# Wider loads of x, more buffers for the first stage's output, and the last v chunks in z's place

### Which function is being tuned?

```python
X = np.fft.rfft(x, axis=1)
y = np.fft.irfft(X * (filt_r + 1j * filt_i)[None], n=3072, axis=1)   # x: 8 x 3072 x 256
x = y.reshape(24576, 256)
logits = x @ w_gate                                # 8 experts
expert_idx = argmax(logits); gate_w = softmax(logits)[expert_idx]
# the first 768 tokens of each expert are kept, the others give rows of zeros
h = relu(disp @ w1[e])                             # 768x256 @ 256x1024
out[i] = gate_w[i] * (h @ w2[e])[pos[i]]           # 768x1024 @ 1024x256
```

### What does the change do?

Each chunk of x is still loaded by two DMAs of 512 KB, but each of them now writes one of the two halves k over all 128 partitions, instead of both halves over 64 partitions. Chunks 3 to 5 of stage A's output went to `v_in` for the first batch and shared `t_out` with chunks 0 to 2 for the others; now they go to `v_in` for the second batch too, and to `y` for the third, and the first rows written to `y` wait for those stores. In the last stage, v chunks 3 to 5 are loaded into `z_in` instead of `v_in`; chunk 3 is issued before the first expert's first weights and chunks 4 and 5 between its first and its second. `ROWS_AFTER` says after which routing steps VectorE makes the rows of the last batch's first five chunks: after steps 16, 18, 21, 23 and 25 instead of 9, 13, 17, 21 and 24.

```diff
@@ -61,7 +61,7 @@
 HOT = 28
 TABLED = 29
 ROUTE_STEPS = 30
-ROWS_AFTER = [9, 13, 17, 21, 24]
+ROWS_AFTER = [16, 18, 21, 23, 25]
 FIRST_ROUTE = [4, 8, 9, 10, 10, 12, 12, 13, 14]
 NEXT_ROUTE = [14, 15, 16, 17, 18, 20, 22, 22, ONE_HOT + 6]
 STEPS_BY = [0, 0, 0, 3, 7, 9, 12, 14, 16, 18, 20, 22, 24, 26, 27, 28]
@@ -250,6 +250,7 @@
         wa_loaded, consts, set_up, gaps_set = sem("wa_loaded"), sem("consts"), sem("set_up"), sem("gaps_set")
         x_first, x_loaded = ([sem(f"{n}{i}") for i in range(NM)] for n in ("x_first", "x_loaded"))
         sums_set, folded, odd_out, e_added = sem("sums_set"), sem("folded"), sem("odd_out"), sem("e_added")
+        v_last = [sem(f"v_last{i}") for i in range(3)]
         a_done, t_evac = sem("a_done"), sem("t_evac")
         t_written = [sem(f"t_written{i}") for i in range(3)]
         tables = [sem(f"tables{i}") for i in range(4)]
@@ -296,11 +297,10 @@
             if t > 0:
                 eng.wait_ge(a_done, (t - 1) * NCH + 2 * (m + 1))
                 eng.nop(nofuse=True)
-            for g in range(2):
-                at = (12 * g + CH * m) * D
-                eng.dma_start(x_in[half(g), m].rearrange("p k f d -> p k (f d)"),
-                              x[t].rearrange("(k n) s d -> n k (s d)", k=2)[:, :, at:at + CH * D]).then_inc(
-                                  (x_first if t in (0, FIRST) else x_loaded)[m], 16)
+            for k in range(2):
+                eng.dma_start(x_in[:, m, k].rearrange("p f d -> p (f d)"),
+                              x[t, half(k)].rearrange("n (g s) d -> g n (s d)", g=2)[:, :, CH * m * D:CH * (m + 1) * D]
+                              ).then_inc((x_first if t in (0, FIRST) else x_loaded)[m], 16)
 
         def z_load(sp, t, g):
             n = t * NG + g
@@ -314,17 +314,23 @@
                 sp.dma_start(z_in[to, n % ZB], zt[t, rows_, g * GP * D:(g + 1) * GP * D]
                              .rearrange("r (p d) -> r p d", d=D)).then_inc(z_loaded[n % ZB], 16)
 
-        def v_load(sp, t, c):
+        def v_buffer(c, alone):
+
+            return z_in if alone and c >= 3 else v_in
+
+        def v_load(sp, t, c, alone):
             if c == 0:
                 for i in range(2):
                     sp.wait_ge(v_written[i], (t + 1) * 128)
             n = t * NCH + c
-            if n >= 3:
+            if alone and c >= 3:
+                sp.wait_ge(b_done, (t + 1) * NH)
+            elif n >= 3:
                 sp.wait_ge(ya_done, n - 2)
             sp.nop(nofuse=True)
             for a in range(2):
-                sp.dma_start(v_in[half(a), c % 3], vt[t, a].rearrange("(n r) (p d) -> (r p) n d", r=2, d=D)
-                             [:, c * CH:(c + 1) * CH, :]).then_inc(v_loaded[c % 3], 16)
+                sp.dma_start(v_buffer(c, alone)[half(a), c % 3], vt[t, a].rearrange("(n r) (p d) -> (r p) n d", r=2, d=D)
+                             [:, c * CH:(c + 1) * CH, :]).then_inc((v_last if alone and c >= 3 else v_loaded)[c % 3], 16)
 
         def sp_stage(sp, t, ai, more):
             for g in range(NG):
@@ -336,18 +342,18 @@
                 if ai is not None:
                     if g == 0:
                         for c in range(3):
-                            v_load(sp, ai, c)
+                            v_load(sp, ai, c, False)
                     elif 2 <= g <= 4:
-                        v_load(sp, ai, g + 1)
+                        v_load(sp, ai, g + 1, False)
 
         def sp_last(sp, t, r):
-            for c in range(3):
-                v_load(sp, t, c)
+            for c in range(4):
+                v_load(sp, t, c, True)
             sp.wait_ge(bi_done, (t + 1) * NG)
             raw_load(sp, r, 0, 0)
+            for c in range(4, NCH):
+                v_load(sp, t, c, True)
             raw_load(sp, r, 0, 1)
-            for c in range(3, NCH):
-                v_load(sp, t, c)
             raw_load(sp, r, 1, 0)
             raw_load(sp, r, 1, 1)
             if r == 0:
@@ -406,7 +412,10 @@
             return wide if alone and c % 2 else low
 
         def pe_product(pe, t, c, a_so_far, alone):
-            pe.wait_ge(v_loaded[c % 3], (t * 2 + c // 3 + 1) * 32)
+            if alone and c >= 3:
+                pe.wait_ge(v_last[c % 3], 32 if t < FIRST else 64)
+            else:
+                pe.wait_ge(v_loaded[c % 3], (t * 2 + c // 3 + (1 if t < FIRST else 0)) * 32)
             if c == 0:
                 pe.wait_ge(t_evac, a_so_far * NCH)
             if alone and c == 1:
@@ -415,7 +424,7 @@
                 pe.wait_ge(ya_evac, t * NCH + c - (1 if alone and c > 0 else 0))
             for a, g in QUADRANTS:
                 mm = nc.tensor.matmul(y_pair(c, alone)[half(g), a].rearrange("p h d -> p (h d)"), wai[half(a), half(g)],
-                                      v_in[half(a), c % 3, 2 * g:2 * g + 2, :], start=True, stop=True)
+                                      v_buffer(c, alone)[half(a), c % 3, 2 * g:2 * g + 2, :], start=True, stop=True)
             mm.then_inc(ya_done, 1)
 
         def turn_bank(i, alone):
@@ -517,7 +526,7 @@
                     pe_table(pe, t - 1, 4)
 
         def t_buffer(t, c):
-            return v_in if t == 0 and c >= 3 else t_out
+            return t_out if c < 3 or t >= FIRST else y if t == FIRST - 1 else v_in
 
         def t_store(eng, t, c):
             for a in range(2):
@@ -526,9 +535,8 @@
                 eng.dma_start(dst, t_buffer(t, c)[half(a), c % 3]).then_inc(t_written[c % 3], 16)
 
         def act_a(act, t, c):
-            n = t * 2 + c // 3
-            if t > 0:
-                act.wait_ge(t_written[c % 3], n * 32)
+            if t > 0 and not (t == FIRST - 1 and c >= 3):
+                act.wait_ge(t_written[c % 3], (t * 2 + (c // 3 if t >= FIRST else 0)) * 32)
             act.wait_ge(a_done, t * NCH + c + 1)
             nc.scalar.copy(t_buffer(t, c)[:, c % 3].rearrange("p (g j) d -> p g (j d)", g=2),
                            a_pair(t, c)[:, :, :, :].rearrange("p g h d -> p g (h d)")).then_inc(t_evac, 1)
@@ -552,6 +560,8 @@
             n = t * 2 + c // 3
             if n > 0:
                 act.wait_ge(y_stored[c % 3], n * 32)
+            else:
+                act.wait_ge(t_written[c], FIRST * 64)
             act.wait_ge(ya_done, t * NCH + c + 1)
             nc.scalar.copy(y[:, c % 3, 2:4, :], y_pair(c, alone)[:, 1]).then_inc(odd_out, 1)
```

### What does the profiler show before the change?

How to read it: one execution, slowest core, us unless ns; L and a number is a source line. 1 busy time by engine, 2 the same in 40 slices (tenths; PEclk the granted TensorE clock), 3 DMA queues, 4 the chain that set the end, 5 groups by cost and what they waited for, 6 DMA issues and landing times.

```text
span 606.1 us, 9962 instructions
## 1 busy us (share of the span) xinstructions
PE 467.6 (77%) x4008; PEld 380.4 (63%) x4008; DVE 263.3 (43%) x390; ACT 204.1 (34%) x342; POOL 221.3 (37%) x193
## 2 busy tenths in 40 slices
PE   2334648548978875666898269999999999999995
PEld 0012214214544442335797269999999999999995
DVE  4424615326546694587680044333442353422220
ACT  1302222234432341434421134443453354533330
POOL 9080010000000000018507731776557855767312
PEclk9759776779997998777899659999999999999998
DMA  8989998979887857948982102296314933085001
GB/s 189 361 286 337 322 323 257 234 231 282 237 230 209 252 152 187 285 145 263 405 277 79 53 20 85 73 395 216 118 53 165 401 121 123 28 302 220 19 28 40
DMA packets 66664, 121.26 MB, mean 200 GB/s; under 512 B 8128, under 2 KB 35504, under 8 KB 66608
## 3 DMA queue, kind: packets, MB, share of 16 engines
q1 hardware_dynamic: 41088, 69.31, 35.5%
q10 hardware_dynamic: 15632, 25.87, 14.0%
q0 software_dynamic: 9888, 25.34, 12.9%
HBM read 60.69 MB, written 59.81 MB: 199 GB/s over the span
## 4 chain that ended last, share of the span: by engine, by line
PE 57%; DMA 14%; DVE 9%; issue 8%; ACT 4%; ACTq 3%; SPq 2%; POOL 1%; POOLq 0%
PE back L1118 20%; PE wide L1104 12%; PE high L1104 11%; DMA x_in<-in_x 5%; PE back L382 5%; DMA t_scratch<-t_out 4%; DMA v_in<-u_scratch 4%; DVE pq L649 3%; PE low L1087 2%; PE wide L369 2%; DVE hot_lo L772 2%; PE low L417 2%; SPq L526 1%; ACT v_out L544 1%; ACT t_out L533 1%
## 5 line engine op out<-in xcount | busy, mean ns | idle before, releaser
L1118 PE MATMUL back<-w2h,hh 128*128 128x256 f32 x384 | 109.8, 286 | 1.0 <-ACT o_out L889 1.0
L1118 PE MATMUL back<-w2h,hl 128*128 128x256 f32 x384 | 108.6, 283 | 0.0
L1118 PE MATMUL back<-w2l,hh 128*128 128x256 f32 x384 | 108.6, 283 | 0.0
L649 DVE TENSOR_TENSOR pq<-wide,fab 128x1024 f32<-128x1024 f32 x48 | 58.7, 1224 | 76.8 <-PE wide L369 76.8
L931 DVE SCALAR_TENSOR_TENSOR hl<-wide,hh 128x384 fp32r<-128x384 f32 x64 | 34.8, 556 | 130.3 <-ACT hh L880 113.4
L1022 POOL DMA_INDIRECT out<-o_out,token x48 | 50.8, 1059 | 85.1 <-ACT o_out L889 72.2
L994 POOL DMA_INDIRECT g_in<-y_rows,token x48 | 51.4, 1072 | 67.1 <-DVE token L803 46.3
L1118 PEld LDWEIGHTS back<-w2h,hh 128*128 128x128 f32 x384 | 73.6, 192 | 1.2 <-ACT o_out L889 1.2
L1118 PEld LDWEIGHTS back<-w2l,hh 128*128 128x128 f32 x384 | 73.7, 192 | 0.0
L1118 PEld LDWEIGHTS back<-w2h,hl 128*128 128x128 f32 x384 | 73.6, 192 | 0.0
L369 PE MATMUL wide<-z_in,wf 64*64 64x256 f32 x384 | 35.1, 437 | 39.1 <-DVE pq L649 25.4
(11 more groups left out here) (123 smaller groups left out, 848.0 us busy)
## 6 DMA issues: line engine op xcount, KB each, us to landing
out<-zero SPq DMA_DIRECT2D x24, 1024.0 KB
w_raw<-in_w SPq DMA_DIRECT2D x16, 1024.0 KB
u_scratch<-v_out ACTq DMA_DIRECT2D x48, 192.0 KB, 3.5
v_in<-u_scratch SPq DMA_DIRECT2D x36, 256.0 KB, 5.7
y_rows<-y ACTq DMA_DIRECT2D x36, 256.0 KB, 3.7
z_in<-t_scratch SPq DMA_DIRECT2D x24, 256.0 KB, 3.6
x_in<-in_x POOLq DMA_DIRECT2D x12, 512.0 KB, 15.8
t_scratch<-t_out ACTq DMA_DIRECT2D x24, 256.0 KB, 6.7
```

The costliest lines, as they stand in the source:

```text
L649: nc.vector.tensor_tensor(pq[:, n % 3], wide[:, :, 0, :].unsqueeze(2).to_broadcast([P, 2, 2, D]), fab[:, h], ALU.mult).then_inc(m_done, 1)
L1118: mm = nc.tensor.matmul(ps[4 + (b * ST + s) % 2][:, 0:D], hx[:, b % 2, f, s * P:(s + 1) * P], wt[:, k, f, :], start=(f == 0 and m == 0), s ...
```

### How long did it take before?

| | us |
|---|---|
| time, median of 3 runs (lowest to highest) | 609.58 (608.97 to 614.02) |
| profiled execution, its own time | 607.95 |
| span of its profile | 606.1 |
| TensorE busy | 467.6 (77%) |
| VectorE busy | 263.3 (43%) |
| ScalarE busy | 204.1 (34%) |
| GpSimd busy | 221.3 (37%) |
| of the span: middle stages and last product, to the first expert block | 0 to about 279 |
| of the span: experts | about 279 to 606 |
| moved by the DMA engines | 121.26 MB, mean 200 GB/s |

### What was predicted before the run?

The prediction saw two places ahead of the experts: store waits where the DMA engines were full, and VectorE's row waits in the last stage. It summed 9 - 1 + 7 = 15 us off 609.6, so 594.5 us, range 585 to 604.

### Faster or slower?

The edit cost 9.6% of the run time.

| kernel | us, median (lowest to highest) | ratio to the kernel before, 95% interval |
|---|---|---|
| before, 10 runs beside the changed kernel | 609.24 (605.86 to 616.21) | |
| changed kernel, 10 runs | 667.21 (664.64 to 672.17) | 1.0964 [1.0919, 1.1008] |

The change costs 58 us. It was forecast at 594.5 us (585 to 604), a gain of 15.

The account below looks back on a forecast made before the run.

Parts of the forecast that it names:

- the loads of x move the same bytes; I count 0 for their new shape: Loads of x: the new shape moves the same bytes, so it was counted as 0 us.
- The slower way that was named, near 617 us: Nine x chunks: two outer parts use DMA engines worse, a few us each, ending near 617; slower by over 1%: 0.07.
- half of the 18.1 us of waits for stores is gained, 9 us: Stage A, second and third batch: six buffers remove ScalarE's four store waits, 18.1 us; full DMA engines leave 9 us gain.
- the new wait of the first rows in y costs 1 us at most: First rows written in y wait for the third batch's stores: a loss of 1 us at most.
- most of VectorE's 10.1 idle us in the last stage go, 7 us: Last stage: chunk 3 before the weights and later rows remove most of VectorE's 3.09 and 7.00 us waits, 7 us gain.

### Why was the prediction wrong?

**The main cause of the measured loss is the new form of the loads of x.** Each load's source in DRAM begins with a part of size two (2 groups of 64 rows), and on the sync queue such loads kept two of the 16 DMA engines busy, read from the share: 0.13 at 53 GB/s, where the kernel before had 189 GB/s from 0 to 15 us and a share of 0.85. The third chunk of the first batch was ready at 66.97 us instead of 18.17. With these loads alone the kernel before goes from 608.6 to 673.3 us; with them taken back alone the changed kernel goes from 667.2 to 606.4; and with the same writes fed from one run of 128 rows, x lying in DRAM in that order, it takes 587.4. The Trainium skill, page "DMA: Bandwidth & Descriptors", section "Why a DMA increments its semaphore by 16 and not by 1", gives the rule: the number of engines is the largest up to 16 that divides the slowest dimension (that is not 1) of both access patterns. The traces agree on the sync queue: a share of 0.13 for a leading 2, 1.03 for a leading 64 and 0.97 for a leading 128. On the GpSimd queue the share was 1.00 with a leading 2, so the share does not show the number there.

**Step "the loads of x move the same bytes; I count 0 for their new shape".** This is the step that failed. It counted bytes, not how many engines move them. Its true size was a loss of 65 us on the kernel before (673.3 against 608.6), and of 61 in the changed kernel (667.2 against 606.4 with the old loads).

**The slower way that was named, near 617 us.** It had the mechanism, an access pattern with two outer parts, but priced it at a few us for each of nine chunks. It is not the same for each. The first batch's loads have nothing to hide behind: with the new loads for its three chunks only the kernel took 650.6 us, against 606.4 with none, 44 us more; its 3.1 MB at 53 GB/s take 59 us (an estimate). With the other six chunks loaded so too it took 667.2, 17 us more. A chance of 0.07 for slower was far too low for a form whose rate no row of the trace had shown.

**Step "half of the 18.1 us of waits for stores is gained, 9 us".** Mis-sized. That full DMA engines would take back part of it was right, but with loads over 64 partitions they took back more than half: the wait for the buffer came back as longer issuing of the stores, 5.54 and 5.43 us instead of 1.26 and 1.27 with the old loads back, and 3.71 and 5.39 in a kernel that also loads 64 partitions at a time but has x handed over in another order. That full engines are the reason for the long issuing is argued from their share (1.05), not tested. The buffers and the last stage together gave 2.3 us in the one (606.4 against 608.6) and 5.9 us in the other (605.1 against 611.0); with the fast loads over 128 partitions they gave 6 to 9 us. What the buffers alone are worth was not measured. In the second of these kernels the middle stage's last copy came 3.4 us sooner than before; with 9 - 1 it was to be 8.

**Step "the new wait of the first rows in y costs 1 us at most".** It held: with the old loads no wait for those stores came up among the waits of the first 200 us, in which the first rows are written.

**Step "most of VectorE's 10.1 idle us in the last stage go, 7 us".** Mis-sized: from the last copy of the middle stage to the tokens it took 40.5 us before and 40.2 with the old loads back, 0.3 us less; the other profiles with the new last stage give 1.5 to 2.9 us (39.0 in the changed kernel, 37.6 with the new loads for the first batch only and 38.8 with x in the other order and 64 partitions a load, all against 40.5; and with the fast loads over 128 partitions 38.1 against 39.7). The prediction had some of the 7 us coming back as weights that land later; most of it did. With the old loads back ScalarE waited 4.61 us for the first expert's second weights, with the next rows' copy behind it in its order, and VectorE waited 9.0 us for rows in place of 10.1. In the profile with 38.8 us these were 2.96 and 6.6 us.

The sum itself is off by a tenth: 609.6 less 15 is 594.6, not 594.5, which changes nothing here.

### What carries over to other kernels?

Before a load gets a new shape, look at the first dimension of its DRAM side as well as at the partitions it writes: 128 partitions at once moved at 354 GB/s when the source was one run of 128 rows and at 53 GB/s when it was 2 groups of 64. Read the DMA share of a stretch where only that load runs: here 0.13 went with two engines' worth of work, and 1.03 at 223 GB/s with engines that are all busy and slow. A wait that goes away while the DMA engines are full is not a gain yet; see whether it comes back as issue time in the same queue, as here 5.5 us in place of 1.3.

### What did the runs show that was not expected?

Loads over 64 partitions keep the DMA engines busy and still move at under two thirds of the rate. With x in the same order in DRAM, 64 partitions a load gave 223 GB/s at a share of 1.03, and 128 gave 354 GB/s at 0.97. The third chunk was ready at 18.46 us and at 11.47, and the kernels took 605.1 us (0.991 of the kernel before) and 587.4 us (0.966). The Trainium skill, page "SBUF — State Buffer", section "Door 1: The DMA port swizzle", states that partitions 0 to 63 reach only 8 of the 16 ports, for about 218 GB/s; the trace's 223 is near it. So the idea behind the new loads was sound, and it is their first dimension that spoiled it.

On the GpSimd queue the leading part of two does something else. The profile pages' lines for that queue, of the changed kernel and of the one with new loads for the first batch only (packets, MB, share of 16 engines):

```profile
q0 software_dynamic: 20640, 25.38, 12.5%
```

```profile
q0 software_dynamic: 9888, 25.34, 12.2%
```

There are 10752 more packets and only 0.04 MB more, some 4 bytes each. 10752 over 12 loads is 896, which is 14 times 64: it looks as if each of the 14 engines without rows got as many tiny packets as the two others got rows (64). That reading is worked out from the counts and was not tested, and so it stays open by what mechanism these loads cost their 17 us. While they ran (105 to 120 us) the DMA share was 1.00 at 272 GB/s, and PE and VectorE did nothing.
